# Splitting an expert's weights during attention, and gathers that nobody waits for: one change to a fused attention and two-stage expert kernel

**Profile.** One profiled execution on the slowest core, in us unless ns is written; L12 is line 12 of the kernel. 1 busy time (PEld: TensorE's weight loads), 2 busy tenths in 40 slices (PEclk: granted clock), 3 DMA queues, 4 the chain that ended last, 5 costly groups with the idle time before them and its releaser, 6 DMA issues.

```text
span 866.4 us, 17392 instructions
## 1 busy us (share of the span) xinstructions
PE 818.4 (94%) x5506; PEld 711.9 (82%) x5507; DVE 400.6 (46%) x746; ACT 306.6 (35%) x661; POOL 460.6 (53%) x492
## 2 busy tenths in 40 slices
PE   6999997299889999999999999999999999999995
PEld 5888886278768888888879889989999898999995
DVE  4877875755534555465543333333232243233221
ACT  4676665122144322442224323223233223223231
POOL 7888886489688865886446314223223214222322
PEclk9999999599999999999999999999999999999998
DMA  7777864467656644774333002002001000100000
GB/s 168 172 187 177 193 158 135 111 185 236 203 172 192 206 158 125 215 213 151 121 121 111 0 1 74 1 1 74 1 1 49 25 0 36 37 0 12 25 1 36
DMA packets 108453, 88.48 MB, mean 102 GB/s; under 512 B 66368, under 2 KB 80192, under 8 KB 108416
## 3 DMA queue, kind: packets, MB, share of 16 engines
q10 hardware_dynamic: 23040, 41.95, 16.1%
q1 hardware_dynamic: 81936, 34.67, 15.4%
q0 software_dynamic: 3440, 11.38, 4.0%
HBM read 72.87 MB, written 15.10 MB: 102 GB/s over the span
## 4 chain that ended last, share of the span: by engine, by line
PE 81%; POOL 8%; issue 4%; DMA 3%; DVE 2%; ACT 1%; SPq 0%; ACTq 0%; POOLq 0%; DVEq 0%
PE tp L1305 11%; PE tp L1307 10%; PE tp L1306 10%; POOL wts L507 6%; PE pt L1307 5%; PE pt L1306 5%; PE pt L1305 5%; PE xo L1305 3%; PE xo L1307 3%; PE xo L1306 3%; PE tp L1240 3%; PE sc L1306 3%; PE sc L1307 3%; PE sc L1305 3%; PE sc L1160 2%
## 5 line engine op out<-in xcount | busy, mean ns | idle before, releaser
L636 POOL TENSOR_TENSOR act_s<-act_f,act_s 128x384 fp32r<-128x384 f32 x96 | 97.6, 1019 | 278.5 <-ACT act_s L827 278.4
L507 POOL TENSOR_TENSOR wts<-stage,wts 128x512 fp32r<-128x512 f32 x160 | 205.5, 1305 | 69.7 <-ACT wts L728 63.8
L728 ACT CAST wts<-stage 128x512 fp32r<-128x512 f32 x160 | 98.6, 620 | 205.3 <-DMA stage<-in_moe_w 93.5
L1305 PE MATMUL tp<-x2T,wts 128*128 128x384 f32 x384 | 130.7, 340 | 0.0
L825 ACT ACTIVATE clamped<-clamped,mhalf 128x384 f32<-128x384 f32 x96 | 59.2, 617 | 199.2 <-DVE clamped L1108 199.2
L1307 PE MATMUL tp<-x2T,wts 128*128 128x384 f32 x384 | 128.9, 336 | 0.0
L1306 PE MATMUL tp<-x2T,wts 128*128 128x384 f32 x384 | 128.7, 335 | 0.0
L1108 DVE TENSOR_SCALAR clamped<-tp 128x384 f32<-128x384 f32 x96 | 53.6, 558 | 149.2 <-PE tp L1307 149.2
L1112 DVE SCALAR_TENSOR_TENSOR act_f<-tp,clamped 128x384 f32<-128x384 f32 x96 | 53.5, 558 | 66.4 <-ACT clamped L825 66.4
L1307 PE MATMUL pt<-wts,act_s 128*128 128x512 f32 x192 | 75.3, 392 | 0.0
L1306 PE MATMUL pt<-wts,act_s 128*128 128x512 f32 x192 | 75.1, 391 | 0.0
(11 more groups left out here) (192 smaller groups left out, 1442.5 us busy)
## 6 DMA issues: line engine op xcount, KB each, us to landing
stage<-in_moe_w ACTq DMA_DIRECT2D x128, 256.0 KB
y_rows<-xg SPq DMA_DIRECT2D x21, 260.0 KB
x<-y_rows SPq DMA_DIRECT2D x6, 780.0 KB, 4.5
qn<-in_q SPq DMA_DIRECT2D x32, 144.0 KB, 3.5
kn<-in_k SPq DMA_DIRECT2D x32, 144.0 KB, 3.7
v<-in_v SPq DMA_DIRECT2D x16, 288.0 KB
x_nat<-xb SPq DMA_DIRECT2D x16, 288.0 KB, 3.8
stage<-in_moe_w_in ACTq DMA_DIRECT2D x16, 256.0 KB
```

The lines of the kernel that those rows point to most:

```text
L507: pool.tensor_tensor(wts[:, par, 1, cols], stage[:, n % STG, :], wts[:, par, 0, cols], ALU.subtract).then_inc(lo_done, 1)
L636: pool.tensor_tensor(act_s[f % 4][:, 1, :], act_f[f % 4][:], act_s[f % 4][:, 0, :], ALU.subtract).then_inc(act_lo, 1)
L728: act.copy(wts[:, par, 0, n * CH:(n + 1) * CH], stage[:, n % STG, :]).then_inc(hi_done, 1)
L1305: pe.matmul(o, stationary(0), moving(0), start=start, stop=False)
```

**Starting point.**

| | us |
|---|---|
| median of 3 runs | 866.46 (865.28 to 867.75) |
| the profiled execution | 868.46 |
| its span, first to last instruction | 866.4 |
| PE busy | 818.4 |
| Pool busy | 460.6 |
| DVE busy | 400.6 |
| ACT busy | 306.6 |

**Reference program.**

```python
# stage 1: attention, batch 4, heads 8, sequence 576, head width 64
q_d = q.reshape(B, H, Sd, 4, D).mean(axis=3)        # the same for k_d, v_d: Sd = 144
out_up = np.repeat(softmax_attention(q_d, k_d, v_d), 4, axis=2)
mask = np.abs(pos[:, None] - pos[None, :]) < 4      # a narrow band
out_local = softmax(where(mask, q @ k.T / 8, -1e9)) @ v
x = (out_up + out_local) as [2304, 512]

# stage 2: eight experts, each token goes to one
logits = x @ w_gate                                  # [2304, 8]
expert = argmax(logits, axis=1)
gate = softmax(logits)[expert]
y = gate * (maximum(x @ w1[expert], 0) @ w2[expert]) # w1: 8 x 512 x 1024, w2: 8 x 1024 x 512

# stage 3: a dense layer of width 2048
h = y @ w_in
g = where(h >= 1, h, where(h <= -1, 0, (h + 1) ** 2 / 4))
out = g @ w_out
```

**Change tried.** It has five parts. **First**, ACT and Pool split the first expert's chunks during attention: in each of the 12 pairs of the loop and in pairs 13 and 14 one chunk, in pair 15 two (`next_first`, `last_firsts`, `first_low`). ACT's load and copy stand ahead of `take_pooled`; Pool's subtraction stands at the end of its pair, behind the subtraction of the maxima. The first two loads are issued ahead of the loop. **Second**, neither ACT nor Pool has anything of the weights left in routing. **Third**, `at_row` is made in two halves, behind `at_slot` and `at_slot_id`, and PE waits for each half by itself; `slot_tok` is made ahead of the tables of slots. **Fourth**, Pool issues six gathers in a row, then hands the first expert's `lo_done` over, and then issues one gather behind each of the second expert's 16 low parts and the last three behind them; it waits for none. SP waits for each gather and adds to `x_ready`. **Fifth**, PE turns slots 0 and 1 straight from `xg`, without DVE's copy.

```diff
+PER = 4
+REST = {12: (6, 0), 13: (7, 1), 14: (14, 2), 15: (15, 3)}
+AT_ENDS = {1: (12,), 2: (13,), 3: (14, 15)}
+AMONG = ()
+NOW = 6
-    gathered = [sem(f"gathered{i}") for i in range(4)]
+    gathered = [sem(f"gathered{i}") for i in range(SLOTS)]
 # SP, behind the store of gate_tok and ahead of offsets_done
+        for s in range(SLOTS):
+            sp.wait_ge(gathered[s], 16)
+            sp.sem_inc(x_ready, 1)
 # Pool
+        def first_low(k, n, slot):
+            cols = bass.ds(n * CH, CH)
+            pool.wait_ge(first_hi, k + 1)
+            pool.tensor_tensor(wts[:, 0, 1, cols], stage[:, slot, :], wts[:, 0, 0, cols], ALU.subtract).then_inc(first_lo, 1)
...
                 pair(4 * b + i, i, 2 * b + (i + 1) // 2, 2)
+                first_low(PER * b + i - 1, (0, 2 * b, 2 * b + 1, NW1 + 2 * b, NW1 + 2 * b + 1)[i], i - 1)
             sum_logits(b)
         for i in range(1, 4):
-            if i > 1:
-                low_part(0, 0, i - 2)
             pair(4 * (B - 1) + i, i, 2 * (B - 1) + (i + 1) // 2, 3 - i)
-        low_part(0, 0, 2)
+            for k in AT_ENDS[i]:
+                first_low(k, *REST[k])
         sum_logits(B - 1)
-        for n in range(3, NCH - LATE):
-            low_part(0, 0, n)
...
-        gather_slots(0, 8, 0, range(NCH - LATE, NCH))
-        for n in range(NW1):
+        for s in range(NOW):
+            gather_slot(s)
+        pool.wait_ge(first_lo, STG + NCH)
+        pool.sem_inc(lo_done, NCH)
+        for n in range(NCH):
             low_part(1, 1, n)
-        gather_slots(8, SLOTS, 1, range(NW1, NCH))
+            gather_slot(NOW + n)
+        for s in range(NOW + NCH, SLOTS):
+            gather_slot(s)
 # ACT
+        def first_load(k, source, slot):
+            act.wait_ge(first_lo, k + 1 + STG - PER)
+            act.dma_start(stage[:, slot, :], source).then_inc(stage_loaded[slot], 16)
+        def first_high(k, n, slot, use):
+            act.wait_ge(stage_loaded[slot], 16 * use)
+            act.copy(wts[:, 0, 0, bass.ds(n * CH, CH)], stage[:, slot, :]).then_inc(first_hi, 1)
+        def next_first(b, i):
+            k = PER * b + i - 1
+            first_load(k + 2, first_rows(b, i + 2) if i < 3 else first_rows(b + 1, i - 2), (i + 1) % PER)
+            first_high(k, 2 * b + i - 1 if i < 3 else NW1 + 2 * b + i - 3, i - 1, b + 1)
...
             if rows_of is not None:
                 take_rows(rows_of, i - 1, 1)
+            if first_chunks is not None:
+                first_chunks()
             take_pooled(m)
...
         act.wait_ge(shifted_done, 1)
         act.activation(lexp[:], shifted[:], ACT.Exp).then_inc(lexp_done, 1)
-        for n in range(10, NCH):
-            next_high(0, 0, 0, n)
+        act.wait_ge(first_hi, NCH)
+        act.sem_inc(hi_done, NCH)
 # DVE
-        dve.tensor_tensor(at_row[:], row_number[:], in_slot[:].unsqueeze(1).to_broadcast([TQ, P, TT]),
-                          ALU.is_equal).then_inc(at_done, 1)
...
+        for half in range(2):
+            tiles = slice(TT // 2 * half, TT // 2 * half + TT // 2)
+            dve.tensor_tensor(at_row[:, :, tiles], row_number[:, :, tiles],
+                              in_slot[:, tiles].unsqueeze(1).to_broadcast([TQ, P, TT // 2]), ALU.is_equal).then_inc(at_done, 1)
...
-        copy_rows(0)
+        dve.sem_inc(xs_done, 2)
         split_x(0)
-        copy_rows(1)
 # PE
         pe.wait_ge(at_done, 3)
         for t in range(TT):
+            if t == TT // 2:
+                pe.wait_ge(at_done, 4)
             e = pe.matmul(sc[0][:, 0:2 * SLOTS], at_row[:, :, t], at_slot_id[:, :, t], start=(t == 0), stop=(t == TT - 1))
...
         def turn_x(s):
-            pe.wait_ge(xs_done, s + 1)
+            if isinstance(s, int):
+                pe.wait_ge(gathered[s], 16)
+            else:
+                pe.wait_ge(xs_done, s + 1)
```

More of the change, by code:

```diff
@@ L75 @@
 GATE, TOK = DM, DM + 1
-LATE = 7
 EARLY = 8
@@ L569, in _ @@
         pool.sem_inc(lg_done, 1)
+        pool.sem_inc(first_lo, STG)
         pool_q(0, 0)
@@ L596, in _, with gather_slot @@
         pool.wait_ge(gate_stored, 16)
[L598 to L608, removed]
-        gather_slots(0, 8, 0, range(NCH - LATE, NCH))
-        for n in range(NW1):
+        def gather_slot(s):
+            pool.indirect_dma_start(xg[:, s, :], None, x_nat, bass.IndirectOffsetOnAxis(ap=slot_tok[:, s:s + 1], axis=0))\
+                .then_inc(gathered[s], 16)
+        for s in range(NOW):
+            gather_slot(s)
+        for k in AMONG:
+            first_low(k, *REST[k])
+        pool.wait_ge(first_lo, STG + NCH)
+        pool.sem_inc(lo_done, NCH)
+        for n in range(NCH):
             low_part(1, 1, n)
-        gather_slots(8, SLOTS, 1, range(NW1, NCH))
+            gather_slot(NOW + n)
+        for s in range(NOW + NCH, SLOTS):
+            gather_slot(s)
         with pool.Fori(0, 3) as i:
@@ L720, in load_chunk @@
         def load_chunk(c, e, n):
-            if not (isinstance(c, int) and c == 0 and n < STG):
-                act.wait_ge(lo_done, NCH * c + n + 1 - STG)
+            act.wait_ge(lo_done, NCH * c + n + 1 - STG)
             act.dma_start(stage[:, n % STG, :], chunk_source(c, e, n)).then_inc(stage_loaded[n % STG], 16)
@@ L745, in next_high, with pair @@
             high_part(c, par, n)
-        def pair(m, i, left, rows_of):
+        def pair(m, i, left, rows_of, first_chunks=None):
             if left >= 1 and i > 0:
@@ L778, in _, with last_firsts @@
         act.sem_inc(rows_evac, 2)
+        for k in range(AHEAD):
+            first_load(k, first_rows(0, k + 1), k)
         with act.Fori(0, B - 1) as b:
             for i in range(1, 5):
-                pair(4 * b + i, i, 2, b)
-        for n in range(AHEAD):
-            load_chunk(0, 0, n)
+                pair(4 * b + i, i, 2, b, lambda: next_first(b, i))
+        def last_firsts(i):
+            for k in AT_ENDS[i]:
+                if k + 2 in REST:
+                    first_load(k + 2, chunk_source(0, 0, REST[k + 2][0]), REST[k + 2][1])
+                first_high(k, *REST[k], B)
         for i in range(1, 4):
-            pair(4 * (B - 1) + i, i, 3 - i, B - 1)
-            next_high(0, 0, 0, i - 1)
+            pair(4 * (B - 1) + i, i, 3 - i, B - 1, lambda: last_firsts(i))
         for h in range(2):
             take_rows(B - 1, PAIRS - 1, h)
-        for n in range(3, 10):
-            next_high(0, 0, 0, n)
         act.wait_ge(shifted_done, 1)
         act.activation(lexp[:], shifted[:], ACT.Exp).then_inc(lexp_done, 1)
-        for n in range(10, NCH):
-            next_high(0, 0, 0, n)
+        act.wait_ge(first_hi, NCH)
+        act.sem_inc(hi_done, NCH)
         act.wait_ge(tables_done, 1)
@@ L1001, in _ @@
         then(dve.tensor_scalar(last_slot, slots_to[one, E - 1:E], -1.0, None, ALU.add))
+        dve.wait_ge(tokens_full, 1)
+        then(dve.tensor_scalar(tok96[:], sc[0][:, 0:SLOTS], float(TQ), None, ALU.mult))
+        dve.tensor_tensor(slot_tok[:], tok96[:], sc[0][:, SLOTS:2 * SLOTS], ALU.add).then_inc(slot_tok_done, 1)
         def over_experts(a, n):
@@ L1317, in turn_x @@
         def turn_x(s):
-            pe.wait_ge(xs_done, s + 1)
+            if isinstance(s, int):
+                pe.wait_ge(gathered[s], 16)
+            else:
+                pe.wait_ge(xs_done, s + 1)
             if not (isinstance(s, int) and s == 0):
                 pe.wait_ge(xT_done, s)
+            rows = xg[:, s, :] if isinstance(s, int) else xs
             for k in range(KD):
-                e = pe.transpose(xT_ps[:, k * P:(k + 1) * P], xs[:, k * P:(k + 1) * P], ident[:])
+                e = pe.transpose(xT_ps[:, k * P:(k + 1) * P], rows[:, k * P:(k + 1) * P], ident[:])
             e.then_inc(xT_full, 1)
```

9 lines of the change are left out of this document (6 added, 3 removed).

**After the run.** Change in run time: -1.7%.

The changed kernel takes 851.7 us (851.4 to 852.9, 4 runs) where the kernel before takes 866.5 in the same comparison: ratio 0.983, interval 0.9815 to 0.9849. The forecast was 851.5. The profiled execution took 852.87 with a span of 850.9, against 868.46 and 866.4 before: 15.5 us of span less, where the sum of the steps was 14.95.

The account below looks back on a forecast made before the run. PE bounds the kernel with 81% of the chain, so edits pay only where the chain leaves PE: routing and the third expert's weights. Terms 0.2 + 6.03 + 0.87 + 0 + 7.35 + 0.5 = 14.95 gave 851.5 us median, range 848 to 860.

Parts of the forecast that it names:

- attention: Attention's pairs: 0.65 us saved at two early DMA issues less 0.45 lost to Pool's added subtraction, 0.2 gained.
- Pool and ACT silent in routing: Routing: `shifted` 1.83 us shorter, `onehot` 1.10, DVE's wait for ACT's exponentials 3.1; sum 6.03, between 3.1 and 6.25.
- halves of `at_row`: Lookup in routing: PE needs only half of `at_row` before starting, gaining 0.87 us, bounds 0.3 and 0.87.
- first slots: Start of the slots: 0.1 us gained without DVE's copy, 0.1 lost with `lo_done` behind six gathers; 0.
- slots 1 to 5: PE's slots ahead of the stall: no gain priced, every slot expected near 12.3 us.
- the stall: PE's slot 5, waiting for the third expert's weights: goes whole, 19.62 to 12.27 us, 7.35 gained.
- the slot behind it: PE's slot after the stall, 13.81 us and 1.54 over: 0.5 counted as gained, bounds 0 and 1.54.
- The 0.65 behind pair 12: Attention: ACT's first two load issues move ahead of the loop, saving 0.65 us, at least 0.
- rival 1: Attention: Pool's subtraction does not quite fit, pairs grow by 0.33 us; 6 lost, 857.5 us; chance 0.14.
- rival 3: Attention: the subtraction comes whole on top of each pair, 12 x 1.30 = 15.6 us; 867.3, slower; chance 0.05.
- S: The end of `slot_tok`, from which the prediction counts times in the slots.
- rival 2: Third expert's stall stays if subtraction and gather take over 3.1 us instead of 2.43; 859.4 us; chance 0.10.

**Why the prediction was right.**

By its own steps, forecast and measured in the profiled executions:

| step | forecast | measured |
|---|---|---|
| attention | 0.2 | 0.06 |
| Pool and ACT silent in routing | 6.03 | 5.93 |
| halves of `at_row` | 0.87 | 0.55 |
| first slots | 0 | 0.56 |
| slots 1 to 5 | 0 | 0.29 |
| the stall | 7.35 | 7.35 |
| the slot behind it | 0.5 | 0.79 |
| the rest | 0 | -0.03 |
| sum | 14.95 | 15.5 |

*Attention.* The 0.65 behind pair 12 came (8.94 to 8.27). Of it 0.31 was gone already, since the first pair ended at 24.64 instead of 24.33 in this execution; 0.1 went at a seam, and the last three pairs lost 0.2. So Pool cost 0.3 where I had 0.45. The last pairs as the place were right; that ACT's wait for the sums of logits collects it was not seen. The margin was read too small, and luckily so: both the waits and the busy time of the stretch give Pool 1.3 to 1.4 us of idleness a pair, which less the 1.30 of a subtraction leaves 0.01 to 0.1. After the change 0.43 are left. Four subtractions raised Pool's busy time in the stretch by 3.88 us, 0.97 each and not 1.30 (rows of instructions that stand back to back overlap by some 0.05; the rest of the difference I can't name). Neither kernel with more work on Pool is rival 1's, which had Pool 0.33 us a pair over what fits: with 128 columns more a pair is 0.08 over, and the total 855.0 for 857.5. The loss that rival 3 names comes only where Pool's work exceeds the pair, and at the seams of batches, not in each pair.

*Routing.* From `shifted` to `onehot` 3.24 became 1.43, and from `onehot` to `lsum` 4.76 became 0.64. `onehot` has 1.02, not the 0.50 that I took, but `lsum` starts 0.64 behind it: what a listed duration holds beyond the start of the next instruction costs DVE nothing. The term was right in sum by this overlap.

*Halves.* PE starts 2.19 behind the start of `at_slot`, before it was 2.98 behind that of `at_row`: 0.79 gained, close to 0.87. The rest went elsewhere: between `lsum` and this work 0.15 came on top, in part because the scan now has to wait for PE's count matmuls. I had said that DVE's three instructions cover these, and they do so no longer: `lsum` no longer stands idle while PE counts. The last 0.09 lies between the start of PE's lookup and the end of `slot_tok` (2.98 for 2.89).

*First slots.* The step "4.46 behind `slot_tok`" is 4.21: PE's transposes ran 0.2 faster; the granted clock was 0.50 from 163 to 167 and 0.88 from 167 to 168, where before it was still 0.50 from 173 to 174. Hidden(0) gained 0.3 more behind turn_x, 2.38 instead of 2.69. The gathers ahead of `lo_done` cost nothing: hidden(0) begins at 169.82, with the sixth gather still to start at 170.03, so Pool's program had gone on ahead of its gathers. By the 1.35 us of rows 4 that gather would start 7.0 behind `slot_tok`, not the 6.7 of the sum; it started 6.8 behind.

*The stall* went whole, and by the path that the prediction gives. Pool begins the third expert at S + 53.9 for the forecast S + 55.3, since the second expert's first subtraction came at S + 11.2 and not at S + 12.6. The first chunk is ready ten us ahead of PE, as forecast, and the eighth at S + 65.3 for S + 65.7, 4.8 ahead of PE where the numbers of the prediction give 5.3. What was wrong is rival 2's threshold. It divides the ten us of the first chunk by 16; with the 4.8 of the eighth it is 2.7 us a subtraction and gather instead of 3.1, against 2.43 measured. Its mechanism is real: with the start 7.4 us later (S + 61.3) 2.1 us of the stall itself are back, and 4.6 over the two steps.

*The slot behind.* The 0.5 was a guess, between 0 and 1.54, and 0.79 came. As the gap stands ahead of a matrix that has been ready for long, and is 0 to 0.9 in kernels without a stall, it isn't priced by anything in the prediction; why it is there stays open.

**What to carry to other kernels.**

Where a slower engine supplies a faster one chunk by chunk, work out the reserve of each chunk and not that of the first. Here it falls from 10 us to 4.8 over eight chunks, and a start that is later by more than the 4.8 comes back as stall. Before you believe a releaser that the profile names, look in the program whether the instruction uses what it delivers. An engine that has slack in the mean can run late for several rounds unseen: look for the one wait that collects it. Work on Pool that nobody waits for still costs beside a chain of small DVE instructions with two SBUF operands; put it where DVE's results are not on the path.

**What the runs showed of the hardware that was not expected.**

DVE instructions of 0.35 us with two SBUF operands took 0.95, 1.41 and 1.30 us when Pool's subtractions of 1.3 us stood back to back, a reduction between them still 0.35; each ended 0.2 us behind the end of a subtraction. 24 bf16 matmuls with 50 columns, each with a weight load, took 2.45 to 2.49 us at a granted clock of 0.50 and at 1.00 alike. After 48 transposes in a row the clock, 1.00 until 161, was at 0.50 between 163 and 167, although PE had been busy for half of the 3 us from 157 and for 2.43 of the next 3.
